# Laying the inputs out for the scan, and scanning the next batch's decays inside the attention of a batch

## What was changed

The host now lays out the inputs. The decays come as `a[batch, partition, step, re or im, lane]`, already transposed and padded to 64 rows, with the left half of each chunk reversed, so that both sides run outwards from the middle and one scan step reads 48 lanes that lie together. q and k come transposed, in one tensor for each unit; v and the output rows have the same reversed order in each left half, and the triangle (`tri`) is replaced by a mask `causal` in that order. On the chip:

- The decays sit in a ring of two batches, in six pieces of 11 steps each (the last has 9). Only batch 0 is normalised and scanned ahead of the attention. The pieces of the other batches are loaded, squared, normalised and scanned inside the attention, one per unit, six to eight units ahead.
- The transposes of the decays and of raw q and k, and the copies behind them, are gone. The scan runs on VectorE alone, three instructions a step: one product of 192 elements and two results of 48.
- ScalarE gathers the decays of a unit from the ring into `pre` (`place_decays`, three copies) and squares them in one instruction of 1024 elements. The root and the logarithm and exponential of a piece now stand in each unit with two table loads.
- Scaling is one product of 1024 elements on VectorE (left side) and one on GpSimd (right side).
- The last chunk of a batch makes no state update, and the first reads no state. The loops over batches are unrolled.
- x is kept by unit, `x_parts[unit, hi or lo, k, 128]`, and the dense stage reads three such pieces of 128 columns in each matmul of 384. Offsets in the arena are moved.

```diff
-                for c, a in enumerate((a_re, a_im)):
-                    sp.dma_start(raw[:, b % 2, c, :, :, :]..., a[b]...).then_inc(raw_in[b % 2], 16)
+            for p in range(NCH):
+                piece(p)
+            for u in range(2):
+                rows(u)
+                values(u)
+            first_half(sp)
+            ...
+            for u in range(UNITS):
+                if u + NCH + 2 < UNITS:
+                    piece(u + NCH + 2)
+                ...
-            for j in range(1, MID):                      # scan, VectorE and GpSimd
-                engine.tensor_tensor(by_re, last, across(0), ALU.mult)
-                link(engine.tensor_tensor(by_im, last, across(1), ALU.mult))
-                engine.tensor_tensor(one(0), by_re[:, :, 0:1, :], by_im[:, :, 1:2, :], ALU.subtract)
-                link(engine.tensor_tensor(one(1), by_re[:, :, 1:2, :], by_im[:, :, 0:1, :], ALU.add))
+            def scan(p, lo, hi):                         # VectorE only
+                for j in range(max(span(p).start + lo, 1), min(span(p).start + hi, span(p).stop)):
+                    last, here = flat[:, r, j - 1, :, :], flat[:, r, j, :, :]
+                    step(nc.vector.tensor_tensor(prod[:, :, :, :], last..., here..., ALU.mult))
+                    nc.vector.tensor_tensor(here[:, RE, :], prod[:, 0, RE, :], prod[:, 1, IM, :], ALU.subtract)
+                    step(nc.vector.tensor_tensor(here[:, IM, :], prod[:, 0, IM, :], prod[:, 1, RE, :], ALU.add))
+            for u in range(UNITS):                       # VectorE
+                p = u + NCH + 1
+                if u + 1 < UNITS:
+                    invert(u + 1)
+                if u == 0:
+                    scan_first(NCH, 0, STEPS)
+                    normalise(p)
+                mask(u, 0)
+                mask(u, 1)
+                if u + 1 < UNITS:
+                    scale(u + 1)
+                if passes_on(u):
+                    update_state(u)
+                if p < UNITS:
+                    scan_first(p, 0, 6)
+                ...
+                dve.wait_ge(xhi_placed, u + 1)
+                nc.vector.tensor_tensor(lo_of(u), xt, hi_of(u).bitcast(F32), ALU.subtract).then_inc(xlo_placed, 1)
+                if p < UNITS:
+                    scan_first(p, 6, STEPS)
+                    ...
+                if p + 1 < UNITS:
+                    normalise(p + 1)
+            def magnitude(p):                            # ScalarE, in unit p - 8
+                root(nc.scalar.activation(mag, mag, ACT.Sqrt))
+                nc.scalar.preload_act_table_set("natural_log_exp_and_others")
+                root(nc.scalar.activation(scl, mag, ACT.Ln, bias=eps[:, 0:1]))
+                nc.scalar.activation(scl, scl, ACT.Exp, scale=-1.0).then_inc(mag_ready, 1)
-                        if ahead:                        # TensorE
-                            transposed(tq, qn, ahead[1], pair)
-                            there = transposed(tk, kn, ahead[1], pair)
+            def add_squares(u):                          # GpSimd
+                nc.gpsimd.tensor_tensor(rcp[:, u % 2, :, :], sq[:, :, RE, :], sq[:, :, IM, :], ALU.add)
+            def scale_right(u):
+                pool.wait_ge(div_ready, u + 1)
+                scaled(nc.gpsimd, u, RIGHT).then_inc(half_by_pool, 1)
```

More of the change, by code:

```diff
@@ L29 @@
 NCH = S // CH
-JT = S // PT
 KC = DM // PT
@@ L278, in batch @@
-            def batch(b, last):
-                for c in range(NCH):
-                    if not (last and c + 2 >= NCH):
-                        ahead = b + (c + 2) // NCH, (c + 2) % NCH
-                        add_squares(*ahead)
-                        scale(*ahead)
-            add_squares(0, 0)
-            add_squares(0, 1)
-            scale(0, 0)
-            scale(0, 1)
-            with pool.Fori(0, B - 1) as b:
-                batch(b, False)
-            batch(B - 1, True)
+            nc.gpsimd.memset(wide[:, :, :, :, :], 0.0).then_inc(wide_set, 1)
@@ L532, in _ @@
-            squares(0, 0)
-            squares(0, 1)
-            edges(0, 0)
-            edges(0, 1)
-            batch(0, True, False)
-            with act.Fori(1, B - 1) as b:
-                batch(b, False, False)
-            batch(B - 1, False, True)
-            place_lt(B * NCH - 1)
-            act.wait_ge(x_back, B * NCH + 1)
-            place_logits(B * NCH - 1)
+            for p in range(NCH):
+                magnitude(p)
+                square(p + 2)
+            magnitude(NCH)
@@ new lines, in _ @@
+                pe.wait_ge(v_landed[u % 3], 16 * (u // 3 + 1))
+                if passes_on(u):
+                    pe.wait_ge(k_rows, 2 * kept(u) + 1)
+                    if kept(u):
+                        pe.wait_ge(state_read, kept(u))
+                for h in range(1, H, 2):
+                    if passes_on(u):
+                        add_to_state(RE, h - 1)
+                    last = score(h)
+                last.then_inc(scored, 1)
+                if passes_on(u):
+                    pe.wait_ge(k_rows, 2 * kept(u) + 2)
@@ L658, in batch @@
-                    if ahead:
-                        there.then_inc(qk_transposed, 1)
-                    last.then_inc(y_done, 1)
-                    if behind:
-                        logits(*((b, c - 1) if c else (b - 1, NCH - 1)), u)
-                    pe.wait_ge(y_copied, u + 2)
-                    for kc in range(KC):
-                        last = nc.tensor.transpose(xt[:, kc, :], yrow[:, kc * PT:(kc + 1) * PT], ident[:, :])
-                    if behind:
-                        last = turn_logits(u - 1)
@@ L668, in batch @@
-                    last.then_inc(x_back, 1)
-            for c in range(2):
-                transposes_may_start(0, c)
-                for bank, rows in ((tq, qn), (tk, kn)):
-                    for pair in range(PAIRS):
-                        last = transposed(bank, rows, c, pair)
-                last.then_inc(qk_transposed, 1)
-            pe.wait_ge(gate_w_split, 1)
-            batch(0, True, False)
-            with pe.Fori(1, B - 1) as b:
-                batch(b, False, False)
-            batch(B - 1, False, True)
@@ L681, in _ @@
-            logits(B - 1, NCH - 1, B * NCH - 1)
-            turn_logits(B * NCH - 1).then_inc(x_back, 1)
+                if c:
+                    pe.wait_ge(wide_ready, kept(u))
+                if u:
+                    pe.wait_ge(y_copied, u)
+                pe.wait_ge(masked, 2 * u + 2)
+                for pair in range(PAIRS):
+                    y = yb[:, pair * 2 * D:(pair + 1) * 2 * D]
+                    if c:
+                        for part in (RE, IM):
+                            nc.tensor.matmul(y, qk[:, par, Q, part, pair, :],
+                                             wide[:, part, pair, :, :].rearrange("p h d -> p (h d)"),
+                                             start=part == RE, stop=False)
+                    for h in (2 * pair, 2 * pair + 1):
+                        last = nc.tensor.matmul(yb[:, h * D:(h + 1) * D], sc[:, h, :], vn[:, u % 3, h, :],
+                                                start=c == 0, stop=c == 0 or h % 2 == 1)
@@ new lines, in _ @@
+                last.then_inc(y_done, 1)
+                if u:
+                    logits(u - 1)
+                pe.wait_ge(y_copied, u + 1)
+                if u:
+                    pe.wait_ge(xhi_placed, u)
+                    pe.wait_ge(xlo_placed, u)
+                for kc in range(KC):
+                    last = nc.tensor.transpose(xt[:, kc, :], yrow[:, kc * PT:(kc + 1) * PT], ident[:, :])
+                last.then_inc(x_back, 1)
+                if u:
+                    turn_logits(u - 1)
@@ L685 @@
+            logits(UNITS - 1)
+            turn_logits(UNITS - 1)
 class Memory:
```

804 lines of the change are left out of this document (368 added, 436 removed).

## The program it belongs to

```python
B, H, S, D = 4, 8, 768, 48
mag = sqrt(a_re**2 + a_im**2)
scale = minimum(mag, 0.999) / (mag + 1e-6)
ar, ai = a_re * scale, a_im * scale              # per batch, head, step, row d
for t in range(S):                               # state: [B, H, D, D], complex
    S_re, S_im = ar*S_re - ai*S_im + outer(k[t], v[t]), ar*S_im + ai*S_re
    y[t] = q[t] @ S_re
x = y laid out as [B*S, H*D] = [3072, 384]
P = exp(x @ w_gate - max); 8 rounds of P /= row sums, P /= column sums, P *= N/E
out = sum over 8 experts of P[:, e] * (relu(x @ w1[e]) @ w2[e])
then: every token to its best expert of w_gate2, relu(x @ w1[e]) @ w2[e] * probability
```

## Baseline

| | |
|---|---|
| median of three runs | 2762.63 us |
| span of the profiled execution | 2746.4 us |
| TensorE matmul busy | 2430.0 us (88%) |
| TensorE weight load busy | 2338.8 us (85%) |
| VectorE busy | 1207.4 us (44%) |
| ScalarE busy | 639.9 us (23%) |
| GpSimd busy | 482.3 us (18%) |

### Its profile

How to read it: one execution, slowest core, us unless ns; L and a number is a source line. 1 busy time by engine, 2 the same in 40 slices (tenths; PEclk the granted TensorE clock), 3 DMA queues, 4 the chain that set the end, 5 groups by cost and what they waited for, 6 DMA issues and landing times. The chain is left out here.

```text
span 2746.4 us, 42612 instructions
## 1 busy us (share of the span) xinstructions
PE 2430.0 (88%) x14562; PEld 2338.8 (85%) x14563; DVE 1207.4 (44%) x1995; ACT 639.9 (23%) x1195; POOL 482.3 (18%) x553
## 2 busy tenths in 40 slices
PE   1300699999999999999999999999999999589998
PEld 1200588888899999999999999999999999578897
DVE  5899655444544433333333333333333332465533
ACT  6500222222312111212111212121211112154332
POOL 3599312212101001101101101100110100022221
PEclk9655777767899999999999999999999999799999
DMA  3200111112100000000000000000000000343210
GB/s 107 70 2 0 24 35 27 35 26 35 36 24 24 1 23 23 22 1 23 23 0 23 23 0 23 23 0 23 23 0 23 24 23 35 109 140 105 100 40 20
DMA packets 117541, 90.42 MB, mean 33 GB/s; under 512 B 77957, under 2 KB 105627, under 8 KB 117472
## 3 DMA queue, kind: packets, MB, share of 16 engines
q1 hardware_dynamic: 113504, 78.68, 10.0%
q0 software_dynamic: 3968, 10.82, 1.2%
HBM read 155.54 MB, written 10.81 MB: 61 GB/s over the span
## 5 line engine op out<-in xcount | busy, mean ns | idle before, releaser
L851 ACT ACTIVATE h_hi<-bank 128x384 fp32r<-128x384 f32 x512 | 250.1, 491 | 1250.1 <-PE bank L966 1250.0
L920 DVE SCALAR_TENSOR_TENSOR h_lo<-bank,h_hi 128x384 fp32r<-128x384 f32 x512 | 284.1, 557 | 576.8 <-ACT h_hi L851 576.8
L966 PE MATMUL bank<-x_hi,w_hi 128*128 (+1 forms) x1536 | 516.4, 336 | 0.1
L966 PE MATMUL bank<-x_lo,w_hi 128*128 (+1 forms) x1536 | 513.9, 335 | 0.0
L966 PE MATMUL bank<-x_hi,w_lo 128*128 (+1 forms) x1536 | 513.8, 335 | 0.0
L978 PE MATMUL bank<-w_hi,h_hi 128*128 128x384 f32 x1536 | 513.3, 334 | 0.0
L978 PE MATMUL bank<-w_hi,h_lo 128*128 128x384 f32 x1536 | 513.1, 334 | 0.0
L978 PE MATMUL bank<-w_lo,h_hi 128*128 128x384 f32 x1536 | 513.0, 334 | 0.0
L940 DVE SCALAR_TENSOR_TENSOR mixed<-bank,gate,mixed 128x384 f32 (+1 forms) x336 | 207.7, 618 | 442.5 <-PE bank L978 442.5
L827 POOL TENSOR_TENSOR w_lo<-w_raw,w_hi 128x1536 fp32r<-128x1536 f32 x30 | 104.6, 3508 | 1339.3 <-ACT w_hi L841 1339.3
L966 PEld LDWEIGHTS bank<-x_hi,w_hi 128*128 128x128 f32 x1536 | 289.0, 188 | 0.2 <-DVEq L888 0.2
(11 more groups left out here) (227 smaller groups left out, 2773.5 us busy)
## 6 DMA issues: line engine op xcount, KB each, us to landing
routed_w_raw<-in_moe_w SPq DMA_DIRECT2D x64, 1536.0 KB, 6.6
w_raw<-in_moe_w SPq DMA_DIRECT2D x32, 768.0 KB, 5.4
raw_decay<-in_a_re SPq DMA_DIRECT2D x4, 1152.0 KB, 5.9
raw_decay<-in_a_im SPq DMA_DIRECT2D x4, 1152.0 KB, 7.1
q_rows<-in_q SPq DMA_DIRECT2D x24, 192.0 KB, 3.5
k_rows<-in_k SPq DMA_DIRECT2D x24, 192.0 KB, 3.9
v_rows<-in_v SPq DMA_DIRECT2D x24, 192.0 KB, 2.9
mixed_rows<-mixed SPq DMA_DIRECT2D x4, 1152.0 KB, 4.6
```

The source lines that it names most:

```text
L851: nc.scalar.activation(h_parts[par][0][:, c, :], h_bank[c], ACT.Relu).then_inc(h_hi, 1)
L920: nc.vector.scalar_tensor_tensor(out=h_parts[par][1][:, c, :], in0=h_bank[c], scalar=0.0, in1=h_parts[par][0][:, c, :].bitcast(F32), op0=A ...
L966: last = nc.tensor.matmul(h_bank[c], w1_parts[half][w][:, k, c * PT:(c + 1) * PT], (mem.xhi, mem.xlo)[x][:, bass.ds(batch, 1), k, side * B ...
```

## Forecast, written ahead of the run

VectorE was taken to bound the first stage and then the attention units, with TensorE waiting. First mask 185 us earlier, the rest up to the dense stage 107 longer: -78 from 2762.6 gives 2685 us, own range 2655 to 2720, wider 2630 to 2745.

## On the chip

Run time went down by 3.2%.

The changed kernel took 2687.36 us in the median (2684.36 to 2689.32, four runs), the kernel before 2769.24 us beside it (2761.11 to 2789.84, four runs). The ratio is 0.9677, 95% interval 0.963 to 0.9725: faster by 3.2%. The forecast was 2685 us, and the range held the time. The profiled execution after took 2684.36 us, its span is 2682.6, so only 1.8 us of an execution lie outside its span. It is the same for the kernel before (one of its later executions took 2769.69 us at a span of 2767.9). Hence most of the 16.2 us between the span and the median of before was a profiled execution faster than the others, not time ahead of the first instruction and behind the last one, as was put above.

What follows compares the result with a forecast made beforehand.

Steps and rivals of the forecast that it cites:

- The first stage: Before the attention, bound by VectorE: first mask at 118.5 instead of 303.6 us, 185 us earlier.
- the scan step: VectorE's scan, one product of 192 elements and two of 48: 0.76 us a step, bounds 0.70 and 1.09.
- the rival of a dear step: Scan step stays dear on VectorE: at 1.09 us a step the kernel takes 2768 us, slower; chance 0.09.
- The 16 periods: Attention units with decay work still to do: VectorE sets 26.6 us each on average, 426 us for sixteen.
- TensorE waits some ten microseconds a unit: Attention units with decay work: TensorE and ScalarE's loop about 25 us, behind VectorE's 27.4.
- The removed transposes: TensorE, transposes of q and k: worth nothing in the first 17 units, counted in the tail's 14 us.
- The tail: Six periods without decay work behind unit 16: 14 us each, 84 us; up to 18 if the clock falls.
- The last unit: From the last unit's first mask to the dense stage: 13 us instead of 14.7, since no state is made.
- The rival of the low clock and slow gathering: Attention: lower TensorE clock, ScalarE's gathering 2.6 us instead of 1.3, tail at 18: 2740 us; chance 0.12.
- GpSimd's holds: GpSimd's two-tile products block VectorE, 3.8 us a unit; rival that they fall into gaps: 2624 us, chance 0.13.
- Table loads: ScalarE's magnitude: 1.28 us a load without drain; rival that loads drain the engine: 2729 us, chance 0.03.
- Dense stage and inputs: Dense stage reading x in three runs stays 1627 us, input waits are covered: 0 added.

Runs made afterwards that it cites:

- The doubled product: The changed kernel with the 192-element product of each scan step inside the attention (179 steps) made twice: 2727.04 us, ratio 0.9846.
- the run without the root: The changed kernel with square root and both table loads left out for the 16 magnitudes made inside the attention: 2662.94 us, ratio 0.9618.
- turns in the pauses: The changed kernel with TensorE turning the identity 12 times at the wait for the keys in units 17 to 22: 2679.05 us, ratio 0.9674.
- the reordered kernel: The changed kernel with key copies ahead of the magnitude, both masks ahead of the reciprocal, and right halves scaled on VectorE: 2627.54 us, ratio 0.9477.

## Looking back

### Why the forecast was right, and where it was not

The number came out within 3 us. Some of that is luck: within the sum a shorter period and a longer tail stand against each other, and the sum's 78 us lie between the 64 by which the profiled spans differ and the 82 between the medians, since the profiled execution of before was a fast one.

- **The first stage** was right: first mask at 116.6 us for 118.5, the first normalisation at 14.8 for about 13.7, the scan step at 0.755 for 0.76. The price line from the earlier trace rows held for a chain; the rival of a dear step is dead.
- **The 16 periods** were forecast at 426 us and took 406. The step that failed is "TensorE waits some ten microseconds a unit", with VectorE behind everything: it waited 5.8 for the keys (81 us in 14 units), and that wait is inside the loop. VectorE's program takes 24.6 us in the longest full unit, not 27.4 (the doubled product and the run without the root both say so), and the loop of ScalarE and TensorE 26.4 where I had "about 25". I had the order of the two the wrong way round in 8 of the 16 units, by errors of 2.8 and 1.4 us. VectorE's surplus was the holds, 3.8 us in the sum and 2.4 measured in the state products, and the wait of 1.6 us for the magnitude, which belongs to the other loop.
- **The removed transposes** were costed at nothing in 17 units, because TensorE waits there. It does wait, but it waits inside the loop that it is part of: 42 us in those 17 units, and 13 in the tail. This is the largest error of reasoning, and it did not touch the sum, because the loop was timed without them.
- **The tail** was forecast at 14 us a period with the clock as in the last two units of before, 18 as the other end. It took 19.1, at a granted clock of 0.60: 30 us more. No tail unit of the changed kernel was at 1.00. With turns in the pauses one took 16.0 at 0.94, and the period of 13.79 at 1.00 is the reordered kernel's. So the clock has the larger part in the 30 us, but the order of the instructions may have one too; no run parts the two. The last unit took 17.9 for 13, at 0.50. The rival of the low clock and slow gathering was half true: the gathering took 2.2 us, nearer to its 2.6 than to my 1.3, and the tail's periods were even longer than its 18; the first 16 were shorter than the forecast, not longer.
- **GpSimd's holds** are real, not lost in gaps: beside L182 the first state product takes 2.02 us instead of 0.56, and ended 0.4 us after it; the second takes 1.51, and ended 0.4 us after GpSimd's addition L236, which comes next on GpSimd. The Trainium skill (SBUF — State Buffer, Terms) has the two engines' shared port pair held for a whole instruction while the other blocks; the trace agrees with it for products of two tiles, and L339, which reads a bank, ran beside L182 in 0.55 us. That removing them was worth nothing at first, and 12 us in the periods later, is the loop's doing. I had GpSimd's product at 2.4 us, and its row says 3.39. But VectorE holds GpSimd as well. L182 on GpSimd starts 0.04 us behind VectorE's product of the left half every time; from the end of that one on it has 2.2 us, near the 2.4:

```profile
346.74 1.22 DVE L182 TENSOR_TENSOR scaled_q_k<-q_k,unit_decay 128x1024 f32<-128x1024 f32 x1
346.78 3.40 POOL L182 TENSOR_TENSOR scaled_q_k<-q_k,unit_decay 128x1024 f32<-128x1024 f32 x1 [6.54 <-DVE q_k L319]
...
348.57 2.02 DVE L343 TENSOR_TENSOR state_by_re<-state_sum,chunk_decay 128x384 f32<-128x384 f32 x1
...
350.13 1.42 POOL L236 TENSOR_TENSOR magnitude<-magnitude,scale 128x432 f32<-128x432 f32 x1
350.51 1.45 DVE L344 TENSOR_TENSOR state_by_im<-state_sum,chunk_decay 128x384 f32<-128x384 f32 x1
```

  L236 of 432 elements, which begins here in the last 0.46 us of L343, takes 1.10 in the run with the right half on VectorE, where no two-tile product is beside it. No run has L182 on GpSimd alone, so the 2.2 us are an estimate from these rows.
- **Table loads** did not drain the engine: 1.28 us at 357.38, and the root followed at 358.68. But the two are 2.6 us of the loop, and leaving them out gave 24 us.
- **Dense stage and inputs**: 0 forecast, 0 seen (1625.4 us from the first product, and no wait of VectorE in the 400 us of the attention ends with a transfer).

The sum: 562.0 for 545 from the first mask on (-20 in the periods, +2 in unit 16, +30 in the tail, +5 at the end), -2 ahead of it: 15 us more than the 2668 of the span.

### What to carry to other kernels

Before costing an edit at nothing because its engine waits, close the loop: write down every chain that returns to its own start in a unit, over all engines, and see whether the engine's wait lies inside the longest. An engine that waits for its own loop is not covered by anything. Where two loops lie within 2 us of each other, try single edits in pairs: the first shortens the one, and only then does the other show its worth. And look whether a copy or a mask that another engine waits for stands behind long work in its own queue; moving the copy of the keys and the masks forward gave 37 us here.

### What the runs showed that was not expected

- A transpose costs TensorE 0.53 us between the state products (L529, tiles of 128 by 64) and 0.16 between those of y, at a granted clock of 0.50, and 0.21 in a row of its own (eight in 1.68 us).
- The granted clock fell from 1.00 to 0.50 within work without a pause (538 to 540 us, above). Equal units took 13.8 us at 1.00 and 20.7 at 0.54.
- The holds go both ways: GpSimd's product of two tiles of 1024 elements takes 3.39 us when VectorE's of the same size (1.22 us) starts 0.04 us ahead of it, and VectorE's next product of two tiles then takes 2.02 us instead of 0.56.
